# Raw weights loaded into the ring itself: ten ring buffers in place of eight and four staging buffers

### What is the reference?

```python
# attention: q, k, v, alpha of 4 x 8 heads x 768 tokens x 48
for t in range(S):
    state = alpha[:, :, t, :, None] * state + einsum('bhd,bhe->bhde', k[:, :, t], v[:, :, t])
    y[:, :, t] = einsum('bhd,bhde->bhe', q[:, :, t], state)
x = y.transpose(0, 2, 1, 3).reshape(3072, 384)

# first block: 4 experts, w1[e] 384 x 1024, w2[e] 1024 x 384
p = domain_probs / (domain_probs.sum(-1, keepdims=True) + 1e-09)
x = sum(p[:, e:e+1] * (maximum(x @ w1[e], 0) @ w2[e]) for e in range(4))

# second block: w_in 384 x 2048, w_out 2048 x 384
h = x @ w_in
out = (h - tanh(h)) @ w_out
```

### What does the change do?

The staging buffers go. Ten ring buffers take their place and that of the eight. A slot's raw weights land where its low half will be; ScalarE copies them to the high half, and the subtraction overwrites the raw words with the low half. A raw load therefore waits for its ring buffer to be free: from the eleventh slot on, for the products and the save of the slot ten before. In the loop, a slot's load is issued five slots ahead and its split made three ahead (the load of a raw slot was issued eight ahead before, the split four ahead); refills are issued five ahead instead of four. Saves are issued in the loop, each at its own slot. In the front the loads of values and of the first four raw slots wait for score levels of units 0 and 1, and the probabilities are sent ahead of the third unit's loads; the third unit's keys stay ahead of the fifth and sixth raw slots. On ScalarE the first splits come behind the carry and the swap of totals, and the fourth comes behind unit 0's lay.

```diff
-RING = 8
-STAGES = 4
+RING = 10
 LEAD = 4
+FIRST_SPLITS = 8
+SPLIT_AHEAD = 3
+LOAD_AHEAD = 5
...
+def saves_of(g):
+    return len(range(g % RING, min(g, SLOTS), RING))
+def fills_of(g):
+    return len([x for x in range(SLOTS, g + 1) if x % RING == g % RING])
...
-        WS = [place(f"WS{n}", RW // 2) for n in range(STAGES)]
+        RAW = [lend(f"RAW{n}", 3 * DM, f"RG{n}", RW, DM) for n in range(RING)]
...
+        def raw(g):
+            return RAW[g % RING][:, :].rearrange("p (x c) -> p x c", c=DM)[:, 0:3:2, :]
...
+            def scored_level(u, level):
+                sp.wait_ge(filled[own(u)], filled_at(u, 3 + 2 * level))
             def stage(g):
-                if g >= STAGES:
-                    sp.wait_ge(w_low, g - STAGES + 1)
-                ws = WS[g % STAGES]
-                done = staged[g % STAGES]
+                if g >= RING:
+                    wait_used(sp, g - RING)
+                    sp.wait_ge(saved[g % RING], 16 * saves_of(g))
+                one, two = raw(g)[:, 0, :], raw(g)[:, 1, :]
+                done = staged[g % RING]
...
-            for u in range(AHEAD):
-                load_values(u)
-            for g in range(STAGES):
-                stage(g)
+            sp.wait_ge(prob_laid, 1)
+            sp.dma_start(probs_d, PT[0:E * NTB * TT, :]).then_inc(prob_saved, 16)
+            scored_level(1, 0)
+            load_values(0)
+            scored_level(0, 1)
+            load_values(1)
+            scored_level(1, 1)
+            stage(0)
+            scored_level(0, 2)
+            stage(1)
+            scored_level(1, 2)
+            stage(2)
+            scored_level(0, 3)
+            stage(3)
+            sp.wait_ge(prob_saved, 16)
+            probs(0)
             attention(0, SCORES[1])
             attention(0, SCORES[1] + 1)
             attention(0, TURN + 1)
-            sp.wait_ge(prob_laid, 1)
-            sp.dma_start(probs_d, PT[0:E * NTB * TT, :]).then_inc(prob_saved, 16)
-            sp.wait_ge(prob_saved, 16)
-            probs(0)
-            for g in range(2):
-                stage(g + STAGES)
+            stage(4)
+            stage(5)
             move_first()
-            for g in range(2, LEAD):
-                stage(g + STAGES)
+            for g in range(6, RING):
+                stage(g)
             attention(0, ATTEND + 1)
-            for g in range(LEAD):
-                save(g)
             for m in range(NTB):
                 for s in range(SLOTS):
...
-                    if m == 0 and g + LEAD < SLOTS:
-                        if g + LEAD + STAGES < SLOTS:
-                            stage(g + LEAD + STAGES)
-                        save(g + LEAD)
-                    elif SLOTS <= g + LEAD < NTB * SLOTS:
-                        refill(g + LEAD)
+                    if RING <= g + LOAD_AHEAD < SLOTS:
+                        stage(g + LOAD_AHEAD)
+                    elif SLOTS <= g + LOAD_AHEAD < NTB * SLOTS:
+                        refill(g + LOAD_AHEAD)
+                    if g < SLOTS:
+                        save(g)
...
             def split_high(g):
-                act.wait_ge(staged[g % STAGES], staged_at(g))
-                if g >= RING:
-                    wait_used(act, g - RING)
-                    act.wait_ge(saved[g % RING], 16 * (g // RING))
-                nc.scalar.activation(ring_split(g, 0), WS[g % STAGES][:, :].rearrange("p (w c) -> p w c", w=2),
-                                     ACT.Copy).then_inc(w_high, 1)
+                act.wait_ge(staged[g % RING], staged_at(g))
+                nc.scalar.activation(ring_split(g, 0), raw(g), ACT.Copy).then_inc(w_high, 1)
...
-            for g in range(LEAD):
-                split_high(g)
             act.wait_ge(zeroed, AHEAD)
-            carry_last(0)
             swap_totals(0)
             swap_totals(1)
+            carry_last(0)
+            for g in range(LEAD - 1):
+                split_high(g)
             lay(0, 0)
             lay(0, 1)
+            split_high(LEAD - 1)
             join(0)
...
-                    if m == 0 and s >= LEAD:
-                        split_high(s + LEAD)
+                    if m == 0 and s + SPLIT_AHEAD >= FIRST_SPLITS:
+                        split_high(s + SPLIT_AHEAD)
...
             def split_low(g):
...
-                nc.vector.tensor_tensor(ring_split(g, 1), WS[g % STAGES][:, :].rearrange("p (w c) -> p w c", w=2),
-                                        ring_split(g, 0).bitcast(fp32), ALU.subtract).then_inc(w_low, 1)
+                nc.vector.tensor_tensor(ring_split(g, 1), raw(g), ring_split(g, 0).bitcast(fp32), ALU.subtract).then_inc(w_low, 1)
```

More of the change, by code:

```diff
@@ L165, in staged_at @@
     n = 0
-    for x in range(g % STAGES, g + 1, STAGES):
+    for x in range(g % RING, g + 1, RING):
         n += 80 if x < SLOTS1 else 32
     return n
+def saves_of(g):
+    return len(range(g % RING, min(g, SLOTS), RING))
+def fills_of(g):
+    return len([x for x in range(SLOTS, g + 1) if x % RING == g % RING])
 def units_at(m, s):
@@ L306, in program @@
         probs_in = sem("probs_in")
-        staged = [sem(f"staged{n}") for n in range(STAGES)]
+        staged = [sem(f"staged{n}") for n in range(RING)]
         w_high = sem("w_high")
@@ L530, in stage @@
                     w1 = w1_d[e:e + 1, :, f0:f0 + P].rearrange("a k f -> k (a f)")
-                    dst = ws[:, 0:DM].rearrange("p (j f) -> p j f", j=KT)
+                    dst = one.rearrange("p (j f) -> p j f", j=KT)
                     main = w1[0:KT * VW, :].rearrange("(j w) f -> w j f", w=VW)
@@ L537, in stage @@
                     w2 = w2_d[e:e + 1, f0:f0 + P, :].rearrange("a k d -> k (a d)")
-                    sp.dma_start(ws[:, DM:2 * DM], w2).then_inc(done, 16)
+                    sp.dma_start(two, w2).then_inc(done, 16)
                 else:
                     f0 = (g - SLOTS1) * P
-                    sp.dma_start(ws[:, 0:DM].rearrange("p (j f) -> p j f", j=KT),
+                    sp.dma_start(one.rearrange("p (j f) -> p j f", j=KT),
                                  win_d[:, f0:f0 + P].rearrange("(j p) f -> p j f", p=P)).then_inc(done, 16)
-                    sp.dma_start(ws[:, DM:2 * DM], wout_d[f0:f0 + P, :]).then_inc(done, 16)
+                    sp.dma_start(two, wout_d[f0:f0 + P, :]).then_inc(done, 16)
             def save(g):
@@ L552, in refill @@
                 if g < SLOTS + RING:
-                    sp.wait_ge(saved[g % RING], 16 * SLOTS // RING)
+                    sp.wait_ge(saved[g % RING], 16 * saves_of(g))
                 w = g % SLOTS
@@ L800, in weights_in @@
                 else:
-                    pe.wait_ge(ring_in[g % RING], 16 * ((g - SLOTS) // RING + 1))
+                    pe.wait_ge(ring_in[g % RING], 16 * fills_of(g))
             def w1(g, part, kt):
@@ L1119, in _ @@
                         g_high(m, f - 1)
-                    if m == 0 and SLOTS1 + f + LEAD < SLOTS:
-                        split_high(SLOTS1 + f + LEAD)
+                    if m == 0 and SLOTS1 + f + SPLIT_AHEAD < SLOTS:
+                        split_high(SLOTS1 + f + SPLIT_AHEAD)
                 g_high(m, SLOTS2 - 1)
@@ L1339, in split_low @@
             def split_low(g):
-                if g in (2, SLOTS1 + LEAD):
+                if g in (2, SLOTS1 + SPLIT_AHEAD):
                     dve.wait_ge(w_low, g)
                 dve.wait_ge(w_high, g + 1)
-                nc.vector.tensor_tensor(ring_split(g, 1), WS[g % STAGES][:, :].rearrange("p (w c) -> p w c", w=2),
-                                        ring_split(g, 0).bitcast(fp32), ALU.subtract).then_inc(w_low, 1)
+                nc.vector.tensor_tensor(ring_split(g, 1), raw(g), ring_split(g, 0).bitcast(fp32), ALU.subtract).then_inc(w_low, 1)
             def paired_raise(u, level):
@@ L1428, in _ @@
                         g_rest(m, f - 1)
-                    if m == 0 and SLOTS1 + f + LEAD < SLOTS:
-                        split_low(SLOTS1 + f + LEAD)
+                    if m == 0 and SLOTS1 + f + SPLIT_AHEAD < SLOTS:
+                        split_low(SLOTS1 + f + SPLIT_AHEAD)
                 g_rest(m, SLOTS2 - 1)
@@ L1536, in split_low @@
                 pool.wait_ge(w_high, g + 1)
-                nc.gpsimd.tensor_tensor(ring_split(g, 1), WS[g % STAGES][:, :].rearrange("p (w c) -> p w c", w=2),
-                                        ring_split(g, 0).bitcast(fp32), ALU.subtract).then_inc(w_low, 1)
+                nc.gpsimd.tensor_tensor(ring_split(g, 1), raw(g), ring_split(g, 0).bitcast(fp32), ALU.subtract).then_inc(w_low, 1)
             for u in range(AHEAD):
@@ L1555, in _ @@
             tabulate(2, 1, 9)
-            for g in range(LEAD, RING):
+            for g in range(LEAD, FIRST_SPLITS):
                 split_low(g)
@@ L1561, in _ @@
                         attention(u, step)
-                    if m == 0 and s >= LEAD:
-                        split_low(s + LEAD)
+                    if m == 0 and s + SPLIT_AHEAD >= FIRST_SPLITS:
```

(1 more changed line is left out.)

### What did one profiled run look like?

How to read it: one execution, slowest core, us unless ns; L and a number is a source line. 1 busy time by engine, 2 the same in 40 slices (tenths; PEclk the granted TensorE clock), 3 DMA queues, 4 the chain that set the end, 5 groups by cost and what they waited for, 6 DMA issues and landing times.

```text
span 1361.4 us, 26618 instructions
## 1 busy us (share of the span) xinstructions
PE 1332.6 (98%) x10589; PEld 1130.9 (83%) x10589; DVE 862.2 (63%) x1698; ACT 569.1 (42%) x1063; POOL 282.6 (21%) x270
## 2 busy tenths in 40 slices
PE   5799999999999999999999999999999999999999
PEld 5778788988888898888898888899888889888888
DVE  6985856966664966565785665595656477333385
ACT  1435356832333741414762323474141476111185
POOL 4766762003331001313000324000132000000000
PEclk9999999999999999999999999999999999999999
DMA  7399788766566656565656656755655465655552
GB/s 230 103 347 307 261 287 290 290 230 225 184 223 224 201 191 219 189 222 191 233 186 202 208 191 218 242 176 193 224 192 180 163 222 186 213 199 191 189 189 87
DMA packets 104683, 289.23 MB, mean 212 GB/s; under 512 B 9936, under 2 KB 64304, under 8 KB 104560
## 3 DMA queue, kind: packets, MB, share of 16 engines
q1 hardware_dynamic: 104128, 287.22, 62.8%
q10 hardware_dynamic: 432, 0.31, 0.1%
HBM read 242.61 MB, written 42.52 MB: 209 GB/s over the span
## 4 chain that ended last, share of the span: by engine, by line
PE 92%; POOL 3%; DVE 2%; issue 2%; DMA 1%; ACT 0%; SPq 0%; DVEq 0%; POOLq 0%; ACTq 0%
PE bank L816 15%; PE bank L817 14%; PE bank L818 14%; PE bank L847 9%; PE bank L848 9%; PE bank L849 9%; PE bank L874 5%; PE bank L872 5%; PE bank L873 5%; PE bank L710 3%; PE bank L768 1%; PE bank L688 1%; PE bank L730 1%; PE bank L740 1%; PE bank L754 1%
## 5 line engine op out<-in xcount | busy, mean ns | idle before, releaser
L1048 ACT ACTIVATE HH<-GG 128x512 fp32r<-128x512 f32 x192 | 121.1, 631 | 606.3 <-PE bank L849 463.3
L816 PE MATMUL bank<-XB,RG 128*128 128x512 f32 x864 | 344.2, 398 | 3.7 <-ACT RG L1040 3.4
L817 PE MATMUL bank<-XB,RG 128*128 128x512 f32 x864 | 338.7, 392 | 0.0
L818 PE MATMUL bank<-XB,RG 128*128 128x512 f32 x864 | 338.4, 392 | 0.0
L1293 DVE SCALAR_TENSOR_TENSOR GG<-bank,PB 128x512 f32<-128x512 f32 x192 | 134.6, 701 | 318.0 <-PE bank L818 318.0
L847 PE MATMUL bank<-HH,RG 128*128 128x512 f32 x576 | 224.3, 389 | 0.2 <-DVE HL L1299 0.2
L848 PE MATMUL bank<-HH,RG 128*128 128x512 f32 x576 | 224.2, 389 | 0.0
L849 PE MATMUL bank<-HL,RG 128*128 128x512 f32 x576 | 224.1, 389 | 0.0
L1497 POOL TENSOR_TENSOR KU<-KU,TOT 128x256 f32<-128x256 f32 x80 | 61.5, 796 | 677.7 <-PE bank L710 677.7
L816 PEld LDWEIGHTS bank<-XB,RG 128*128 128x128 f32 x864 | 162.1, 188 | 41.1 <-ACT RG L1040 3.5
L818 PEld LDWEIGHTS bank<-XB,RG 128*128 128x128 f32 x864 | 162.2, 188 | 34.8
(11 more groups left out here) (121 smaller groups left out, 1687.5 us busy)
## 6 DMA issues: line engine op xcount, KB each, us to landing
RG<-scratch SPq DMA_DIRECT2D x240, 768.0 KB, 4.3
scratch<-RG SPq DMA_DIRECT2D x48, 768.0 KB, 5.0
VS<-vp SPq DMA_DIRECT2D x11, 768.0 KB, 5.8
WS<-w SPq DMA_DIRECT2D x32, 192.0 KB, 3.4
PB<-probs SPq DMA_DIRECT2D x6, 1024.0 KB, 8.5
AU<-qka SPq DMA_DIRECT2D x11, 512.0 KB, 5.3
R<-qka SPq DMA_DIRECT2D x11, 512.0 KB, 5.5
KU<-qka SPq DMA_DIRECT2D x11, 512.0 KB, 5.4
```

Of the source, the lines that this page charges most:

```text
L816: nc.tensor.matmul(out, w1(g, 0, kt), x_part(m, 0, kt), start=(kt == order[0]), stop=False)
L817: nc.tensor.matmul(out, w1(g, 0, kt), x_part(m, 1, kt), start=False, stop=False)
L818: last = nc.tensor.matmul(out, w1(g, 1, kt), x_part(m, 0, kt), start=False, stop=(kt == order[-1]))
L1048: nc.scalar.activation(HH[:, h_slot(g)], GG[:, h_slot(g)], ACT.Copy).then_inc(high, 1)
```

### How long did it take before?

| | |
|---|---|
| time, median of 3 runs (lowest, highest) | 1365.77 us (1365.39, 1366.83) |
| the profiled execution: its own time, and its span | 1363.26 us, 1361.4 us |
| PE busy over the span | 1332.6 us (98%) |
| DVE, ACT, POOL busy over the span | 862.2, 569.1, 282.6 us |
| PE busy in 160 to 250 us | 89.78 of 90 us |
| granted clock of PE | 1.00 in all slices |
| save of a slot (scratch<-RG), 768 KB: issue to landing, median | 5.0 us |
| DMA share in 80 to 100 us | 0.97 |

### Faster or slower?

New time over old: 1.0035, so close to no change.

The changed kernel takes 1370.01 us (median of 14 runs, 1366.97 to 1374.03), the kernel before 1365.58 us (14 runs, 1361.97 to 1367.27). The ratio is 1.0035, with a 95% interval of 1.0025 to 1.0044: by it the change costs about 4.8 us (the medians lie 4.4 us apart).

The account below looks back on a forecast made before the run. The prediction took TensorE, nearly full from 160 us on, to set the end, so only earlier idle time could be won: 1365.8 - 1.2 - 1.1 - 0.8 = 1362.7 us, between 1359.8 and 1367.0.

Parts of the forecast that it names:

- three gains, 1.2, 1.1 and 0.8 us: TensorE idle time to be saved: 1.2 at 96 to 99 us, 1.1 at 145 to 152 us, 0.8 in the front.
- the change can only win idle time: TensorE was busy for 89.78 of the 90 us from 160 on, so only idle time before that could be won.
- the split and its sizes stay the same: Splitting of the weights was taken as unchanged; no gain or loss was counted for it.
- The way to slower that the prediction named: Loads wait for the save ten slots before; ScalarE waits slot after slot; about 1369 us, chance of slower 0.16.
- ScalarE's wait of 5.21 us for raw weights: Wait for a staging buffer to be emptied before slot 8's raw weights load; it should vanish with ten slots loadable.
- TensorE's 1.22 us for VectorE: TensorE's idle time at 96 to 99 us, waiting for VectorE's GG; should vanish with ScalarE's 5.21 us wait.
- Half of the 2.16 us idle at 145 to 152 us: VectorE reaches the third unit's attention earlier, saving TensorE 1.1 us of idle time there.
- The front gains 0.8 us: Values and raw weights follow the keys less closely into one queue, saving half of TensorE's 1.6 us for KUb.

### Why was the prediction wrong?

**The main cause.** Each slot's weights are split three slots before their products instead of four, and that is one slot too few: TensorE waits four times for a split, 7.9 us in all, and after the two longest waits runs at half clock for some 3.4 us, about 1.7 us lost each time. The old kernel with nothing changed but this lead (its loads and saves moved along) shows the same four waits of 7.9 us and takes 1.0074 of its time (1.0055 to 1.0093); the changed kernel with the lead put back to four shows none of them and takes 0.9987 (0.9975 to 0.9999). The two long waits come from GpSimd's order: 7.35 us of preparing the next attention unit stand between two of its splits. Little of the three slots of lead was left by then, GpSimd having waited 2.68 us for ScalarE's high half: the split ahead of that work ended 2.3 us before its own slot (123.81 and 126.10 us). The next slot was due 4.2 us later, but its split took 7.35 + 1.79 = 9.1 us, so 2.6 us were missing, and TensorE stood for 2.67. With the lead of four the split ahead of the same work ended 6.4 us before its slot (123.94 and 130.32 us), and TensorE was busy throughout. Putting GpSimd's split ahead of that work instead, at a lead of three, removed the two long waits but brought 13.9 us of waits for keys, and the kernel took 1381.22 us. At the start of the second block VectorE's splits, 4.1 us apart, leave two smaller holes.

**The step that failed.** The sum of the prediction has three gains, 1.2, 1.1 and 0.8 us, and no term for the shorter lead of a split over its products: that was put at nothing. The prediction held that the change can only win idle time, that the split and its sizes stay the same, and of the shorter lead it weighed only the time from a load to its split (two slots instead of four), never the time from the split to its products (three instead of four). In the profiled executions the gains were larger than forecast, 3.05 us in front and 3.54 us of old idle time in the loop; the losses were 7.9 us of waits for splits and 5.1 us at half clock. The way to slower that the prediction named, ScalarE waiting again for raw weights slot after slot, did not happen: the trace of the changed kernel has no such wait in the loop. Its price, about 1369 us, came near the measured 1370.01, but by luck, since the cause was another. The slowdown came by a part of the change that stood in the diff as one constant, and the rows that tell it are GpSimd's, which the prediction did not use.

**Ten buffers take away ScalarE's wait of 5.21 us for raw weights, and with it TensorE's 1.22 us for VectorE.** Both waits went (between 96 and 99 us TensorE is now busy for 3.00 of 3 us), but the reason given is not borne out. With the ten buffers and the lead put back to four, ScalarE waits 10.6 us for raw weights, in six pieces of at most 2.9 us, against 11.4 us in five before, and TensorE's 1.22 us stays away all the same. With the old buffers and the lead of three both waits are gone as well. So the waits for raw weights in the loop went with the shorter lead, and what took the 1.22 us away in the changed kernel is not separated.

**Half of the 2.16 us idle at 145 to 152 us is saved.** Wrong. TensorE is full there in the changed kernel, behind the hole at 130 us. Where the lead of four takes that hole away, the idle time returns whole, 0.27 + 1.89 us as before, only 2.16 us earlier (the longer wait, for VectorE's XB, ends at 149.02 instead of 151.18 us). VectorE gained nothing on TensorE there.

**The front gains 0.8 us, half of TensorE's wait for the second unit's keys.** Wrong in place and size: the gain was larger, and elsewhere. That wait hardly moved (1.58 to 1.52 us). The first slot's products start 3.05 us earlier, and with the loads of values and raw weights put back behind the keys they start at 63.89 us instead of 59.67 (one profile): the gain comes from holding those loads back. Where it arises can be followed only in part. With the loads not held back TensorE stops inside runs of 64 small products and the profile names nothing that ends these stops: 4.6 us of such waits between 14 and 34 us before the change, 2.0 us after it, with a DMA share of 1.06 and 0.64 at 16 to 24 us. What TensorE lacked in them is not shown. The Trainium skill ("Runtime: NRT & Kernel Launch", Instruction fetch mechanics) says that an engine fetches its instructions over a DMA queue of its own, and no run here shows whether that is the cause.

**Why 3 us won in front and 3.5 us of idle time removed did not win the change.** They were spent three times: on the 7.9 us of waits for splits, on half clock behind the two holes, and on half clock for 3.3 us early in the loop (61.3 to 64.6 us), which the profiled execution before did not have and the one after did. With the lead of four only the last of these stays (clock 0.57 at 61.6 to 64.9 us) and 3.3 us of smaller waits come in the loop; the change is then worth 0.13%, with an interval that ends just short of nothing (0.9975 to 0.9999).

### What carries over to other kernels?

When a producer on one engine and a consumer on another share a pipeline, count the lead twice, from load to producer and from producer to consumer, and hold each against the longest piece of other work that stands in order before the producer on its engine. Do not count the lead in slots of the program alone: three slots of 4.08 us last longer than the 7.35 us of other work and a split of 1.8 us together, and yet they were too few here, since the splits ahead of that work already came late, behind waits of 5.59 and 2.68 us for a third engine, ScalarE. Read from the trace how long a producer's result lies ready before its consumer takes it, just ahead of the longest piece. That time and one slot more must cover the piece and the producer's own work: here 2.3 + 4.2 us against 9.1 us with the lead of three, and 6.4 + 7.2 us against 9.2 us with the lead of four. Idle time that you see on a full engine before a change tells what can be won, not what can be lost.

### What did the runs show of the hardware?

A short hole costs more than itself. TensorE stood still for 2.67 us at full clock, and from the moment it went on, the granted clock was 0.50: nine products of a slot took from 133.01 to 136.74 us, 3.73 us, where the same nine take 2.04 us at full clock (130.32 to 132.36 us with the lead of four). So 1.7 us were added to 2.7. The Trainium skill ("TensorE: Matmul & The Clock Gate", What's actually happening) says that the clock is granted by how busy TensorE has recently been; the rows agree, with a clock of 1.00 up to the hole and half behind it. The second hole, of 2.68 us, was followed by a clock of 0.54, and the two holes of the old kernel with the lead of three, of 2.68 and 2.67 us, by 0.50 and 0.54.

The half clock is not always paid for. In the changed kernel's front the granted clock was 0.50 at 24 to 40 us, and yet the front ended 3.05 us earlier than at full clock before. The small products there hardly felt it: 64 of them (64x32) took 1.88 us at 10.04 us, at a clock of 1.00, and 63 took 1.90 us at 26.98 us, at 0.50.

Nor does every wait bring it. The profiled execution of before waited 3.36 us ahead of its first slot and went on at full clock (1.00 at 62.7 to 66 us), while the old kernel with the lead of three, with the same front, waited 3.20 us there and had a clock of 0.53 at 62.7 to 66 us. Why runs of one kernel differ by up to 7 us (1366.97 to 1374.03 us after the change) stays open: the mean granted clock of a run does not order their times (1370.91 us at 0.997, 1366.97 us at 0.991).
